# One cycle for each query tile, three rooms of probabilities, and GpSimd scaling the raw queries

## The diff under test

The loop goes by tiles. TensorE's cycle `c` makes the scores of both units of tile `c` one after the other, then the transposes of the second last unit made before, the bits (in cycles 2 and 4 of a pair), `weigh(c - 2)`, `turn_output(c - 3)`, and the other transposes. The probabilities have three buffers in place of two. The logits are made for groups of two tiles in place of three. The two halves of the next pair's `high_k` and `high_q` are spread over cycles 0, 1, 3 and 4, and the scaling of the raw queries is made by GpSimd between `scale_bits` and `low_q`. To make room in SBUF, the constants share one tensor, `ones` is one column that is broadcast, and `phi` is held once instead of twice.

```diff
-LT = 3
+LT = 2
-    probs = sb("probs", [P, 2, S])
+    probs = sb("probs", [P, 3, S])
...
-        def bits_step(w):
-            p, r = divmod(w, UNITS)
-            if r in (3, 7) and p + 1 < PAIRS:
-                return p + 1, (r - 3) // 4
+        def bits_in(c):
+            p, r = divmod(c, TILES)
+            if r in (2, 4) and p + 1 < PAIRS:
+                return p + 1, r // 2 - 1
             return None
...
# GpSimd
+            def scale_q(pair, h):
+                pool.wait_ge(q_hi[h], pair + 1)
+                pool.wait_ge(bits_done, 2 * pair + h + 1)
+                pool.tensor_scalar(raw[0:D, 0, h], raw[0:D, 0, h], SCALE, None, ALU.mult).then_inc(q_scaled[h], 1)
...
                     scale_bits(p, h)
+                    scale_q(p, h)
                     low_q(p, h)
...
# ScalarE
-            def scale_q(pair, h):
-                act.wait_ge(q_hi[h], pair + 1)
-                act.wait_ge(bits_done, 2 * pair + h + 1)
-                act.activation(raw[0:D, 0, h], raw[0:D, 0, h], ACT.Copy, scale=SCALE).then_inc(q_scaled[h], 1)
-
-            def prepare(w):
-                p, r = divmod(w, UNITS)
-                for h in range(2):
-                    for n, what in enumerate((high_k, high_q, scale_q)):
-                        if p + 1 < PAIRS and r == 2 + 4 * h + n:
-                            what(p + 1, h)
+            def prepare(c):
+                p, r = divmod(c, TILES)
+                if p + 1 < PAIRS:
+                    for n, what in enumerate((high_k, high_q, high_k, high_q)):
+                        if r == (0 if p else 1) + n + n // 2:
+                            what(p + 1, n // 2)
...
-                if u >= 2:
-                    act.wait_ge(pt_written, 2 * u - 2)
+                if u >= 3:
+                    act.wait_ge(pt_written, 2 * u - 4)
...
-            for w in range(UNIT_ALL + 4):
-                if w < UNIT_ALL:
-                    exp_unit(w)
-                if w % 2 == 0 and w >= 4:
-                    copy_ot((w - 4) // 2)
-                if 1 <= w <= UNIT_ALL:
-                    copy_pt(w - 1)
-                prepare(w)
+            for c in range(3, OUT_ALL + 2):
+                if is_unit(2 * c - 2):
+                    copy_pt(2 * c - 2)
+                for u in (2 * c, 2 * c + 1):
+                    if is_unit(u):
+                        exp_unit(u)
+                copy_ot(c - 2)
+                if is_unit(2 * c - 1):
+                    copy_pt(2 * c - 1)
+                prepare(c)
...
# VectorE
-            def step(w):
...
+            def cycle(c):
+                for u in (2 * c, 2 * c + 1):
+                    if is_unit(u):
+                        row_max(u)
+                if bits_in(c):
+                    stage_bits(*bits_in(c))
+                if is_unit(2 * c - 2):
+                    copy_pt(2 * c - 2)
+                keep_output(c - 3)
+                if c <= OUT_ALL:
+                    denominators(c - 1)
+                    inverses(c - 1)
+                if is_unit(2 * c - 1):
+                    copy_pt(2 * c - 1)
...
# TensorE
-            def step(w):
-                if 2 <= w + 1 < UNIT_ALL:
-                    scores(w + 1)
-                if 1 <= w <= UNIT_ALL:
-                    turn_probs(w - 1)
-                if w % 2:
-                    if bits_step(w):
-                        take_bits(*bits_step(w))
-                    if 3 <= w < UNIT_ALL + 3:
-                        weigh((w - 3) // 2)
-                elif w >= 4:
-                    turn_output((w - 4) // 2)
+            def cycle(c):
+                for u in (2 * c, 2 * c + 1):
+                    if is_unit(u):
+                        scores(u)
+                if is_unit(2 * c - 2):
+                    turn_probs(2 * c - 2)
+                if bits_in(c):
+                    take_bits(*bits_in(c))
+                if c <= OUT_ALL:
+                    weigh(c - 2)
+                turn_output(c - 3)
+                if is_unit(2 * c - 1):
+                    turn_probs(2 * c - 1)
+                if c == OUT_ALL + 1:
+                    weigh(c - 2)
```

More of the change, by code:

```diff
@@ L50 @@
 RING3 = 12
+GROUPS = TILES // LT
+GROUP_ALL = GROUPS * PAIRS - 1
 COPY_AT = 4
@@ L73, in sb @@
         return t
-    const = sb("const", [P, 2 * P + SLOTS + 2])
+    c_cols, rv_cols, st_cols, small_cols = P + SLOTS + 2, 4 * TILES, 16, 7 * SLOTS + 2
+    stats = sb("stats", [P, c_cols + rv_cols + st_cols + small_cols])
+    const = stats[:, 0:c_cols]
     ident = const[:, 0:P]
[L78 to L85, removed]
+    fold4 = const[:, P:P + SLOTS]
+    bit_shift = const[:, P + SLOTS:P + SLOTS + 1]
+    ones = const[:, P + SLOTS + 1:P + SLOTS + 2]
+    rv = stats[:, c_cols:c_cols + rv_cols].rearrange("p (t h) -> p t h", h=2)
+    st = stats[:, c_cols + rv_cols:c_cols + rv_cols + st_cols]
+    small = stats[:, c_cols + rv_cols + st_cols:c_cols + rv_cols + st_cols + small_cols]
+    phi4 = sb("phi4", [P, KT, 2, SLOTS])
     region_x = at[0]
     x = sb("x", [P, PAIRS * TILES * P])
+    ring_n = sb("ring_n", [P, OWN - RUN, KT, 512])
     region_lg = at[0] + 4 * TOK * SLOTS
-    logits = sb("logits", [P, TOK + 4 * LT, SLOTS])
+    logits = sb("logits", [P, 2 * TOK, SLOTS])
     lsum = logits[:, 0:TOK]
     lg = logits[:, TOK:TOK + 4 * LT].rearrange("p (a h t) s -> p a h t s", a=2, h=2)
-    ring_n = sb("ring_n", [P, OWN - RUN, KT, 512])
-    region_a = at[0]
+    xt = sb("xt", [P, LT, P])
+    proj32 = sb("proj32", [D, 32])
+    region_w = at[0]
+    region_a = region_w + 512
     bits = sb("bits", [P, HALF], F32R)
@@ L106, in bucket_attention_soft_moe_tanh_ffn @@
     vn = (vn_even, vn_odd)
-    bits_h1 = nc.alloc_sbuf_tensor_at("bits_h1", [P, HALF], F32R, offset=at[0] + 4 * S)
-    probs = sb("probs", [P, 2, S])
+    bits_h1 = nc.alloc_sbuf_tensor_at("bits_h1", [P, HALF], F32R, offset=at[0] + 8 * S)
+    probs = sb("probs", [P, 3, S])
     pt = sb("pt", [P, 2, 2, S])
-    xt = sb("xt", [P, LT, P])
-    proj32 = sb("proj32", [D, 32])
     slot_bytes = 4 * KT * 512
@@ L131, in bucket_attention_soft_moe_tanh_ffn @@
     assert at[0] == region_x + 4 * PAIRS * TILES * P
-    si = nc.alloc_sbuf_tensor_at("si", [P, 512], F32, offset=region_phi)
+    si = nc.alloc_sbuf_tensor_at("si", [P, 512], F32, offset=region_lg + 4 * KT * SLOTS)
+    assert region_lg + 4 * KT * SLOTS + 4 * 512 <= region_w
     dd = nc.alloc_sbuf_tensor_at("dd", [P, TOK, SLOTS], F32, offset=region_lg)
@@ L242, in unit, with is_unit @@
             return p, r % 2, r // 2
-        def bits_step(w):
-            p, r = divmod(w, UNITS)
-            if r in (3, 7) and p + 1 < PAIRS:
-                return p + 1, (r - 3) // 4
-            return None
+        def bits_in(c):
+            p, r = divmod(c, TILES)
+            if r in (2, 4) and p + 1 < PAIRS:
+                return p + 1, r // 2 - 1
+            return None
+        def is_unit(u):
+            return 0 <= u < UNIT_ALL
         STEPS = CHUNKS * FT
@@ L285, in bucket_attention_soft_moe_tanh_ffn @@
         joined_before = [0]
-        for g in range(2 * PAIRS):
-            joined_before.append(joined_before[g] + (2 if g // 2 % KT else 1))
+        for g in range(GROUP_ALL):
+            joined_before.append(joined_before[g] + (2 if g // GROUPS % KT else 1))
         def bank_of(J):
@@ L360, in _ @@
             load_v(1)
-            sp.dma_start(phi8[:, :, :, :], phi).then_inc(c_phi, 16)
+            sp.dma_start(phi4[:, :, :, :], phi).then_inc(c_phi, 16)
             next_raw(1)
@@ L430, in add_logits @@
             def add_logits(g):
-                p, half = divmod(g, 2)
-                b, t0 = p // KT, half * LT
+                p, part = divmod(g, GROUPS)
+                b, t0 = p // KT, part * LT
                 into = lsum[:, b * TILES + t0:b * TILES + t0 + LT, :]
@@ L448, in _ @@
                     low_k(p, h)
-                    if h == 0 and p > 1:
-                        add_logits(2 * p - 3)
+                    if p > 1:
+                        add_logits(GROUPS * (p - 2) + 1 + h)
                     scale_bits(p, h)
+                    scale_q(p, h)
                     low_q(p, h)
-                add_logits(2 * p - 2)
-            for g in range(2 * PAIRS - 3, 2 * PAIRS - 1):
+                add_logits(GROUPS * (p - 1))
+            for g in range(GROUPS * (PAIRS - 2) + 1, GROUP_ALL):
                 add_logits(g)
@@ L507, in exp_unit @@
                 total = 8 + 2 * (n % 2) + h
-                act.activation(probs[:, h].rearrange("p (a n) -> p a n", a=2),
+                act.activation(probs[:, u % 3].rearrange("p (a n) -> p a n", a=2),
                                score[h][:, :].rearrange("p (a n) -> p a n", a=2)[:, :, 0:HALF], ACT.Exp,
@@ L522, in copy_ot @@
                 act.wait_ge(pv_done, n + 1)
+                if n and n % LT == 0:
+                    act.wait_ge(x_written, n)
                 act.activation(xt[:, n % LT], ox[:, 0:P], ACT.Copy).then_inc(ot_copied, 1)
@@ L542, in _ @@
```

(101 more changed lines are left out.)

## The computation

```python
# q, k, v: (2, 8, 768, 64); proj: (64, 6)
q_bits = (q @ proj > 0); k_bits = (k @ proj > 0)        # 6 bits -> bucket of each row
mask   = q_bucket[..., :, None] == k_bucket[..., None, :]
scores = np.where(mask, q @ k.T / 8, -1e9)
attn   = exp(scores - scores.max(-1, keepdims=True))
attn  /= attn.sum(-1, keepdims=True) + 1e-9
x      = (attn @ v) as (1536, 512)
x      = soft_moe(x, phi, w1, w2)                       # logits = x @ phi, 8 experts x 4 slots
h      = x @ w_in;  out = (h - tanh(h)) @ w_out
```

## Baseline

| what | value |
|---|---|
| time, median of 3 runs | 458.75 us (457.12 to 458.78) |
| span of the profiled execution | 456.4 us |
| TensorE matmul busy | 443.9 us, 97% |
| ScalarE busy | 353.0 us, 77% |
| VectorE busy | 341.9 us, 75% |
| GpSimd busy | 162.2 us, 36% |
| chain that ended last, share of TensorE | 91% |
| granted TensorE clock, 20 to 290 us | 1.00 of full speed |

### Profiler output for the unedited kernel

One profiled execution on the slowest core, in us unless ns is written; L12 is line 12 of the kernel. 1 busy time (PEld: TensorE's weight loads), 2 busy tenths in 40 slices (PEclk: granted clock), 3 DMA queues, 4 the chain that ended last, 5 costly groups with the idle time before them and its releaser, 6 DMA issues.

```text
span 456.4 us, 9725 instructions
## 1 busy us (share of the span) xinstructions
PE 443.9 (97%) x3491; PEld 356.4 (78%) x3491; DVE 341.9 (75%) x780; ACT 353.0 (77%) x677; POOL 162.2 (36%) x230
## 2 busy tenths in 40 slices
PE   8999999999999999999999999889999999999996
PEld 7788888898888888988988534355788888888885
DVE  4777677767867776777776576379999899979991
ACT  7787888878878888788776154188999999999961
POOL 4242551633515525245000010025455455535530
PEclk9999999999999999999999999989999999999999
DMA  8228329175283471842954999930000200020002
GB/s 310 74 56 307 101 46 348 38 231 182 47 316 83 120 274 40 278 141 48 394 226 162 378 422 421 419 157 0 2 0 1 93 1 2 0 93 0 1 1 92
DMA packets 23743, 67.37 MB, mean 148 GB/s; under 512 B 2704, under 2 KB 11792, under 8 KB 18576
## 3 DMA queue, kind: packets, MB, share of 16 engines
q1 hardware_dynamic: 23472, 66.60, 41.1%
q10 hardware_dynamic: 224, 0.16, 0.1%
HBM read 58.09 MB, written 3.15 MB: 134 GB/s over the span
## 4 chain that ended last, share of the span: by engine, by line
PE 91%; DMA 4%; DVE 2%; ACT 1%; issue 1%; SPq 0%; POOL 0%; DVEq 0%; ACTq 0%; POOLq 0%
PE b L1010 15%; PE b L995 14%; PE b L1200 10%; PE b L1201 10%; PE b L1202 10%; PE b L982 9%; PE b L983 7%; DMA ring_b<-in_w 4%; PE b L1118 3%; PE b L965 3%; PE b L1187 2%; PE b L1028 2%; PE b L1052 1%; PE b L1032 1%; PE b L1226 1%
## 5 line engine op out<-in xcount | busy, mean ns | idle before, releaser
L753 DVE TENSOR_REDUCE st<-b 128x1 f32<-128x768 f32 x96 | 91.4, 952 | 57.9 <-PE b L983 57.9
L465 POOL TENSOR_TENSOR uu<-uu,sq 128x256 f32<-128x256 f32 x94 | 70.8, 776 | 103.2 <-ACT uu L602 103.2
L508 ACT ACTIVATE probs<-b,st 128x768 f32<-128x768 f32 x96 | 95.0, 989 | 11.1 <-DVE st L756 7.9
L519 ACT ACTIVATE pt<-b 128x512 f32<-128x512 f32 x96 | 56.9, 592 | 36.2 <-PE b L995 36.2
L995 PE MATMUL b<-const,probs 128*128 128x128 f32 x576 | 78.8, 273 | 0.0
L1200 PE MATMUL b<-woh,gh 128*128 128x512 f32 x192 | 76.0, 396 | 0.0
L1201 PE MATMUL b<-wol,gh 128*128 128x512 f32 x192 | 75.2, 392 | 0.0
L982 PE MATMUL b<-kt,qt 96*128 96x384 f32 x192 | 74.1, 386 | 0.8 <-ACT probs L508 0.5
L995 PEld LDWEIGHTS b<-const,probs 128*128 128x128 f32 x576 | 66.6, 141 | 5.5 <-DVE pt L765 0.3
L426 POOL TENSOR_TENSOR kt<-raw,kt 64x256 fp32r<-64x256 f32 x48 | 33.8, 728 | 99.2 <-ACT kt L478 99.2
L983 PE MATMUL b<-kt,qt 128*128 128x384 f32 x192 | 65.3, 340 | 0.0
(11 more groups left out here) (132 smaller groups left out, 780.1 us busy)
## 6 DMA issues: line engine op xcount, KB each, us to landing
ring<-in_w SPq DMA_DIRECT2D x16, 1024.0 KB, 9.2
ring_b<-in_w SPq DMA_DIRECT2D x9, 1024.0 KB, 8.1
raw<-in_k SPq DMA_DIRECT2D x16, 384.0 KB, 4.3
raw<-in_q SPq DMA_DIRECT2D x16, 384.0 KB, 4.3
ring_n<-in_w SPq DMA_DIRECT2D x4, 1024.0 KB, 11.4
wo_raw<-in_w_out SPq DMA_DIRECT2D x4, 1024.0 KB, 9.6
win<-in_w_in SPq DMA_DIRECT2D x4, 1024.0 KB, 12.1
ring_x<-in_w SPq DMA_DIRECT2D x3, 1024.0 KB, 9.7
```

The source lines that it names most:

```text
L465: ins = pool.tensor_tensor(uu[:, r, cols], uu[:, r, cols], sq[:, r, cols], ALU.mult)
L508: act.activation(probs[:, h].rearrange("p (a n) -> p a n", a=2), score[h][:, :].rearrange("p (a n) -> p a n", a=2)[:, :, 0:HALF], ACT.Exp, ...
L519: act.activation(pt[:, n % 2, h, 0:PT_A], turned(u)[:, 0:PT_A], ACT.Copy).then_inc(pt_a, 1)
L753: dve.tensor_reduce(neg, score[h][:, :].rearrange("p (a n) -> p a n", a=2)[:, :, 0:HALF], AX.XY, ALU.max, negate=True).then_inc(max_done, 1)
```

## A guess before measuring

The prediction took TensorE to bound the attention loop. Joined scores were to save 4.8 us and waits at 7 pair boundaries to cost about 6, a sum of +1.2 us: 460 us, range 452 to 467.

## On the chip

The kernel now needs 3.6% more time.

The changed kernel takes 474.82 us (median of 4 runs, 474.18 to 476.91); the kernel before, run beside it, 458.56 us. The ratio is 1.0365 (95% interval 1.0339 to 1.0392): 3.65% slower, outside the predicted range. The profiled execution of the changed kernel took 475.03 us, with a span of 473.2 us.

A forecast was written before the change was run, and what follows sets the result against it.

The forecast's parts named there:

- The first boundary: Between the first two pairs: no figure of its own, counted among 7 boundaries with a TensorE wait of 0.7 to 1.0 us.
- the sum: Whole kernel: -4.8 us from joined scores and +6 us from boundary waits, giving +1.2 us, within half a per cent.
- The other boundaries: Between later pairs: TensorE waits 0.7 to 1.0 us for low parts and masks; 5 to 7 us over all 7 boundaries.
- both chains and their near tie: Pair boundary, after high_q: low parts ready near 11.2 us, masks landed near 11.5 us, TensorE wanting both at 10.5 us.
- The gain from joined scores: Attention loop, TensorE: one of two score starts per tile goes, about 0.1 us of 4.49, 4.8 us over 48 tiles.
- ScalarE's loop: Attention loop: two exponentials and three copies stay just under TensorE's 4.4 us; no gain and no loss counted.
- The rival that this loop breaks the cycle: Attention loop: ScalarE's work exceeds 4.4 us, no gap saved, boundary waits stay: 467 us; slower by over 0.5% had chance 0.39.
- The stages behind: After the attention: they keep their work and only shift; no gain or loss counted.

## Review

### Why the prediction was wrong

The prediction was 460 us (452 to 467), no measurable change; measured were 474.82 us against 458.56, 3.65% slower.

**The main cause.** The new cycle rounds the second head's queries (`high_q` on ScalarE) so late that TensorE stands at every boundary between pairs. Behind that step hang the copy of the queries and, in the same queue, the masks, by DMA: 4.8 us until TensorE may start. The new order leaves 3.8 us before the scores are due, the old one 10.0. With nothing but ScalarE's two steps for the second head made one cycle earlier in every pair, 14.9 of the 16.3 us went: 459.93 us, 1.0039 of the kernel before (1.0023 to 1.0055). The other suspect, GpSimd's slower scaling of the queries, put into the old order alone, left the time as it was (458.87 us, 1.0002).

**The first boundary: the step that failed.** The prediction counted 0.7 to 1.0 us at each of 7 boundaries alike. But in the first pair the steps sit in cycles 1, 2, 4 and 5, not 0, 1, 3 and 4, as the diff says outright. There `high_q` starts when TensorE already waits; TensorE stood 5.7 us, and the first boundary cost 9.15 us in all, in place of 1.0 at most. With only that pair's last two steps one cycle earlier, the wait was 1.0 us and the kernel took 469.86 us, 5.0 less by the medians (7.6 less by the spans of the two profiled executions).

**The clock: missing from the sum.** After the 5.7 us in which TensorE did nothing, its granted clock was 0.50, the lower of its two levels, over 46 to 52 us; with the first pair's steps moved it was 1.00 there, and the same work took 3.0 us less. By "TensorE: Matmul & The Clock Gate" in the Trainium skill (section "Part 1: The HAM clock gate") the array falls to half of its clock after idling; the trace agrees with its 0.50.

**The other boundaries: right in mechanism, a little small.** The prediction had the parts ready 0.7 to 1.0 us late; the wait was 1.0 us at the boundary near 172 us, and six boundaries cost 6.07 us net of what the tiles gained. A pair took 30.85 us, against 29.57 with the second head's steps earlier, so each boundary cost 1.3 us, the wait and 0.3 more. The prediction also named both chains and their near tie: GpSimd's low parts were ready at 172.33, the restart came at 172.73. The tie has an end, though: with the scaling back on ScalarE the low parts were ready 1.7 us before the restart, and the wait stayed (477.5 us). The DMAs decide, and GpSimd's 2.12 us for the scaling (estimated 2.2) are covered by them. By "GPSIMD Engine Reference" in the Trainium skill (section 3.1), a tight loop's best case of 1.8 cycles an element at 1.2 GHz would make this, as an estimate, 1.15 us; the trace has 2.12, so the measurement decides.

**The gain from joined scores: half.** The prediction took 0.1 us per tile, 4.8 us in all. The gap of one run of scores is gone (the second unit's matmuls follow the first's at 0.18 us), but a plain tile fell from 4.49 to 4.44 us only, 2.4 us over 48 tiles: where the output's transpose used to run between transposes and scores almost for free (the scores started 0.02 us behind it), 0.16 us now lie between its start and the next transposes. With the second head's steps earlier a whole pair took 29.56 us against 29.90, so the gain is real.

**ScalarE's loop.** It was said to fit just under TensorE's 4.4 us. It did: with the steps earlier, the only waits of the scores on the exponential were 1.3 us in all, 1.0 of them while the pipeline filled. The rival that this loop breaks the cycle, which was to be the way to 467 us, didn't come about; the slower time came another way.

**The stages behind.** Said to shift only: 206.1 us from the last `weigh` to the end before, 206.8 after.

**Filling the deeper pipeline: put at nothing.** Between the first two `weigh` 6.36 us pass, 1.9 more than in the kernel before. The sum had no term for this.

What is left of the change without the late steps, about 0.4%, isn't located. In the profiled execution with all of the second head's steps earlier, the filling (1.9 us) and the first boundary (1.4 us) are given back by the tiles: from the first `weigh` to the last it took as long as the kernel before, within 0.1 us. Its span was 2.0 us longer, and 1.6 of them lie before the first `weigh`, where the unmoved changed kernel was only 0.2 us late; so they can be chance of one execution. Nor was it tried whether placing the masks ahead of the copy would shorten the 4.8 us; their bits were ready before `high_q` ended (166.54 against 167.93).

### What to carry to other kernels

When a loop is reordered, list for each operand that is prepared ahead when its last step ends and when it is first used, and put the full chain behind that step, DMA issue and landing too, against the gap (here 4.8 us against 10.0, 3.8, and in the first pair less than nothing); do it for the first round by itself, as its schedule is often another. A step moved off a busy engine is worth nothing if that engine isn't on the path (here 458.87 us with the scaling moved, 458.33 without). And an idle stretch of TensorE of several microseconds must be priced with the slow clock behind it, here 3.0 us beside the 4.7 us of wait that were avoided with it.

### What the runs showed of the hardware

- A wait of 5.7 us was followed by some 6 us at a granted clock of 0.50; waits of 1.0 us, and one of 1.50 us, by none. In the run with the scaling back on ScalarE, the clock also fell after a wait of only 1.69 us (0.89 over 75 to 90 us), a second fall in that execution after the one at the first boundary.
- GpSimd's multiplication by a constant on 64 partitions took 1.16 us for 384 columns and 2.12 us for 768, thus, as an estimate from these two, 2.5 ns a column and 0.2 us fixed. ScalarE took 0.83 us for the same 768.
- A placing of 48 KB of masks within SBUF landed 2.0 us after its issue, the 192 KB copy of queries 2.9 us; but four masks are issued one after the other, 2.6 us in all. By "DMA: Bandwidth & Descriptors" in the Trainium skill (section "Anatomy of one DMA — SWDGE (gpsimd) path"), a DMA issued by GpSimd has about 2.0 us of fixed cost. The masks are issued by SyncE, and the trace has the same 2.0 us for them.
